# The products of probabilities and v, per head on 64 columns of the array

### What is the reference?

```python
scores = cap * np.tanh(scale * np.matmul(q, k.transpose(0, 1, 3, 2)) / cap)
scores = scores - np.max(scores, axis=-1, keepdims=True)
attn = np.exp(scores)
attn = attn / (np.sum(attn, axis=-1, keepdims=True) + 1e-09)
x = np.matmul(attn, v)                       # to (B * S, H * D)
x = (1 / (1 + np.exp(-(x @ w_gate)))) * (x @ w_val) @ w_out
h = x @ w_in
return (h * np.cos(h)) @ w_out2
```

### What was edited?

Each chunk's product of a head uses only its own 64 columns of v and writes its own 64 partitions of the bank; chunk 3 stays one matmul over all columns. Four products of chunks 0 and 1 of both heads go in the third step of a pair, those of chunk 2 and 3 in the fourth; the first and second step have none. The waits for both heads stand together ahead of the first product.

```diff
-            def times_v_alone(pr, d, half):
+            def times_v_alone(pr, half):
+                out = o_alone(pr)
                 if half == 0:
-                    for x in (TILES * pr + t for t in ((2, 3) if d == 0 else (4, 6))):
-                        e.wait_ge(*copied(x))
-                    e.wait_ge(s_v0ld[d], 16 * (pr + 1))
-                    if d == 0:
-                        e.wait_ge(*normalised(min(TILES * (pr + 1), ALONE * TILES - 1)))
-                    if d == 0 and pr >= 2:
+                    for t in (2, 3, 4, 6):
+                        e.wait_ge(*copied(TILES * pr + t))
+                    for d in range(2):
+                        e.wait_ge(s_v0ld[d], 16 * (pr + 1))
+                    e.wait_ge(*normalised(min(TILES * (pr + 1), ALONE * TILES - 1)))
+                    if pr >= 2:
                         e.wait_ge(s_x, pr - 1)
-                for c in (0, 1) if half == 0 else (2, 3) if d == 1 else (2,):
-                    m = e.matmul(o_alone(pr)[:, 0:S], v_whole[d][:, c, :, :].rearrange("p a d -> p (a d)"),
-                                 pt_alone[pr % 2][:, c, d * S:(d + 1) * S], start=(d == 0 and c == 0), stop=(c == CH))
+                for c in (0, 1) if half == 0 else (2,):
+                    for d in range(2):
+                        m = e.matmul(out[D * d:D * (d + 1), 0:S], v_whole[d][:, c, d, :],
+                                     pt_alone[pr % 2][:, c, d * S:(d + 1) * S], start=(c == 0), stop=False, skip_group_check=True)
+                        if c == 2 and d == 0:
+                            m.then_inc(s_pv, 1)
                 if half == 1:
-                    m.then_inc(s_pv, 1)
+                    e.matmul(out[:, 0:S], v_whole[1][:, CH, :, :].rearrange("p a d -> p (a d)"),
+                             pt_alone[pr % 2][:, CH, S:2 * S], start=False, stop=True, skip_group_check=True).then_inc(s_pv, 1)
@@
                 i, r = divmod(m - NG - 2, NG)
-                if 0 <= i < PAIRS:
-                    times_v_alone(i, r // 2, r % 2)
+                if 0 <= i < PAIRS and r >= 2:
+                    times_v_alone(i, r - 2)
```

### What did one profiled run look like?

The page is one execution under the profiler, slowest core; times in us unless marked ns, Lnnn a source line. Parts: engine busy times, 40 slices in busy tenths (PEclk is TensorE's granted clock), DMA queues, the critical chain, the costliest instruction groups (busy, mean ns, idle before and its releaser), DMA issues.

```text
span 1186.7 us, 16923 instructions
## 1 busy us (share of the span) xinstructions
PE 1170.4 (99%) x5763; PEld 1058.3 (89%) x5763; DVE 758.7 (64%) x1354; ACT 643.3 (54%) x1179; POOL 718.5 (61%) x598
## 2 busy tenths in 40 slices
PE   7999999999999999999999999999999999999998
PEld 5769999899999989998999999999999998988898
DVE  8951148887774277876666787884123276779972
ACT  8941146567551366656655476664333445667641
POOL 7978967889954336663645756634589668660000
PEclk9999999999999999999999999999999999999999
DMA  4569996777655778888768788877665561324543
GB/s 159 159 234 316 317 310 218 267 236 238 221 201 196 248 231 252 258 251 255 238 233 273 250 243 261 257 232 205 227 213 209 213 224 67 120 73 149 180 130 115
DMA packets 127863, 257.50 MB, mean 217 GB/s; under 512 B 49824, under 2 KB 59808, under 8 KB 127776
## 3 DMA queue, kind: packets, MB, share of 16 engines
q1 hardware_dynamic: 124176, 250.89, 65.3%
q10 hardware_dynamic: 3600, 5.51, 1.3%
HBM read 187.99 MB, written 52.69 MB: 203 GB/s over the span
## 4 chain that ended last, share of the span: by engine, by line
PE 80%; DVE 8%; ACT 5%; issue 2%; POOL 2%; SPq 1%; DMA 1%; ACTq 0%
PE acc L1268 20%; PE acc L1267 20%; PE acc L1269 20%; PE s_ps L1164 3%; PE s_ps L1165 3%; PE acc L1219 2%; PE acc L1418 2%; PE acc L1420 2%; PE acc L1419 2%; DVE scratch L2344 2%; PE t_ps L1239 2%; ACT scratch L1831 2%; ACT scratch L1829 1%; DVE t_ps L2342 1%; PE t_ps L1241 1%
## 5 line engine op out<-in xcount | busy, mean ns | idle before, releaser
L908 POOL TENSOR_TENSOR w_lo<-w_lo_whole,w_hi 128x768 fp32r<-128x768 f32 (+1 forms) x100 | 195.0, 1954 | 31.1 <-ACT w_hi L1675 25.7
L1267 PE MATMUL acc<-x_hi,w_hi 128*128 128x448 f32 x576 | 211.3, 367 | 0.0
L1268 PE MATMUL acc<-x_lo,w_hi 128*128 128x448 f32 x576 | 210.9, 366 | 0.0
L1269 PE MATMUL acc<-x_hi,w_lo 128*128 128x448 f32 x576 | 210.8, 366 | 0.0
L1267 PE MATMUL acc<-h_hi,w_hi 128*128 128x448 f32 x480 | 176.9, 369 | 0.0
L1268 PE MATMUL acc<-h_lo,w_hi 128*128 128x448 f32 x480 | 175.5, 366 | 0.0
L1269 PE MATMUL acc<-h_hi,w_lo 128*128 128x448 f32 x480 | 175.3, 365 | 0.0
L908 POOL TENSOR_TENSOR pt_lo<-pt_lo_whole,pt_hi 128x1344 fp32r<-128x1344 f32 x24 | 74.7, 3114 | 127.6 <-ACT pt_hi L1591 127.6
L1267 PEld LDWEIGHTS acc<-x_hi,w_hi 128*128 128x128 f32 x576 | 108.2, 188 | 9.6 <-issue 0.2
L1268 PEld LDWEIGHTS acc<-x_lo,w_hi 128*128 128x128 f32 x576 | 108.2, 188 | 9.6 <-issue 0.2
L1269 PEld LDWEIGHTS acc<-x_hi,w_lo 128*128 128x128 f32 x576 | 108.2, 188 | 9.3
(11 more groups left out here) (310 smaller groups left out, 2849.9 us busy)
## 6 DMA issues: line engine op xcount, KB each, us to landing
w_lo<-w_pair SPq DMA_DIRECT2D x96, 384.0 KB, 4.0
w_lo_whole<-w SPq DMA_DIRECT2D x88, 384.0 KB, 3.9
w_hi<-w_pair SPq DMA_DIRECT2D x72, 384.0 KB, 4.4
w_pair<-w_lo SPq DMA_DIRECT2D x52, 384.0 KB, 4.6
qk_in_whole<-qk SPq DMA_DIRECT2D x37, 512.0 KB, 6.5
w_pair<-w_hi SPq DMA_DIRECT2D x36, 384.0 KB, 5.1
w_lo<-w_pair SPq DMA_DIRECT2D x21, 512.0 KB, 4.8
w_hi_whole<-w SPq DMA_DIRECT2D x21, 512.0 KB, 4.0
```

Source lines behind the costliest of these rows:

```text
L908: return e.tensor_tensor(out, whole, f32(hi), ALU.subtract)
L1267: e.matmul(out[:, 0:S], w_hi[u % HI][:, wb, :], a_hi[:, kb, :], start=first, stop=False)
L1268: e.matmul(out[:, 0:S], w_hi[u % HI][:, wb, :], a_lo[:, kb, :], start=False, stop=False)
L1269: return e.matmul(out[:, 0:S], w_lo[u % LO][:, wb, :], a_hi[:, kb, :], start=False, stop=last)
```

### What were the times without the change?

| | |
|---|---|
| median of three runs | 1186.11 us (1185.4 to 1187.66) |
| profiled execution | 1188.53 us, span in the trace 1186.7 us |
| TensorE matmuls (PE) busy | 1170.4 us, 99% of the span |
| VectorE (DVE) / GpSimd (POOL) / ScalarE (ACT) busy | 758.7 / 718.5 / 643.3 us |
| products with v of the alone pairs (L1219) | 84 records, 23.2 to 81.7 us, 540 ns each |

### What happened to the run time?

The edit cost 1.1% of the run time.

The changed kernel takes 1200.49 us (median of five, 1198.51 to 1202.47) against 1186.11 us before: a ratio of 1.0111, with an interval of 1.0098 to 1.0124. By the medians it is 14.4 us slower, by the ratio about 13.2 us. The profiled execution is the fastest of the five, 1198.51 us with a span of 1196.7 us, while the one of before, 1188.53 us, lies above all its timed runs; the two spans are only 10.0 us apart.

What follows compares the result with a forecast made beforehand. TensorE was taken to set the pace, with VectorE and ScalarE right behind: at most 9 us saved over six pairs, cut by VectorE's room, bunching and a near-zero tail to 1 to 2 us, giving 1184.8 us, range 1180.5 to 1189.

Steps and rivals of the forecast that it cites:

- the sum: Whole kernel: up to 9 us saved on TensorE over six pairs, mostly not kept, leaving 1 to 2 us saved.
- TensorE's passes: Alone pairs: 14 passes of 0.375 us, 5.25 us a pair, become 3.75 us if the halves overlap, 1.5 us less.
- the room on the other engines: Alone pairs: VectorE's mean of 9.01 out of 9.50 us leaves 0.49 us per window, about 2.5 us over five periods.
- the tail: Last pair: all products wait 1.06 us for the last copies, then save 1.5 us; gain near nothing.
- The open step: Products of two heads side by side: whether both column halves work at once, unshown; if so, 1.5 us less per pair.
- a pair's period: Alone pairs on TensorE: taken as 57.77 - 48.42 = 9.35 us, of which 14 passes are 5.25 us.
- The 9.5 us windows: Profile stretches in the alone pairs: TensorE busy 9.50 of 9.50 us, VectorE 9.17 and 8.85, ScalarE 9.30 and 8.87.
- the other engines would keep most of the gain: Alone pairs: of at most 9 us saved on TensorE, VectorE's room allows about 2.5 us over five periods.
- the bunching that the prediction named: Steps of a pair: two hold 1.88 us of products each and two hold none, which takes some gain back; not sized separately.
- The way named to the slower side: Halves do not overlap: 5.25 us per pair bunched, tail 1.06 us later, about 0.5 us lost per pair, 1190 us; slower 0.22.
- the forecast gain: Whole kernel: 1 to 2 us saved, to 1184.8 us; faster by over 0.2% given 0.36.

### Why was the prediction wrong?

The prediction was 1184.8 us with a range of 1180.5 to 1189; the kernel took 1200.49.

**The main cause was not in the sum at all: v comes late.** The step that failed is the wait for v: the prediction priced TensorE's passes, the room on the other engines and the tail, and put the loads of v at nothing, without a reason. The change let both v buffers go only at the end of a pair, while the queue issues its loads in order, so that v of head 1 stood behind weights (and, in the pair before last, q and k). TensorE stood 3.01 and 6.16 us for v in the last two pairs, and the passes right behind these waits ran at a granted clock of 0.50 and 0.55: eight took 3.19 us against 1.66 in an undisturbed pair, twelve took 4.31 us against 2.40 with v on time. With a second buffer for v alone the changed kernel took 1189.68 us, a ratio to before of 1.0023 instead of 1.0111, while the same buffer brought the kernel before nothing (1.0005). The first layer then started at 83.67 us instead of 94.64: that is 10.97 of the 12.95 us by which the change had put it off (81.69 us before). The waits and the slow passes add up to more, 12.6 us, because some of it is there with v on time too: a wait of 1.35 us for copies in place of the one for v, and eight passes in 2.58 us. With one buffer, but the load of head 1's v right behind that of head 0, the kernel took 1190.75 us. And the products moved to the new steps but left on all 128 columns took 1207.88 us, with 6.8 us of waits for v: the move causes the wait, not the columns.

**The open step, whether the halves overlap, came out better than assumed.** The prediction gave the eight passes of a pair's first two chunks five slots of 0.375 us, 1.88 us, if the halves overlap. From the timeline of the changed kernel's TensorE, a pair that did not wait for v:

```profile
51.77 1.72 PE L1221 MATMUL acc<-h_hi_whole,v_hl_whole 128*64 128x448 f32 x8 [0.82 <-ACT h_hi_whole L1576]
53.43 0.55 PE L1185 MATMUL t_ps<-ident,h_lo_whole 128*128 128x128 f32 x3
...
55.25 0.97 PE L1221 MATMUL acc<-h_hi_whole,v_hl_whole 128*64 128x448 f32 x4
56.15 1.02 PE L1226 MATMUL acc<-h_hi_whole,v_hl_whole 128*128 128x448 f32 x2
57.01 0.49 PE L1185 MATMUL t_ps<-ident,h_lo_whole 128*128 128x128 f32 x3
```

Eight passes, with the products alternating between the halves, take 1.66 us; four passes on one half, with the 64-column products left in the old four steps, took 1.65 us. That is a full factor of two. A pair's products hold TensorE 1.66 + 0.90 + 0.86 = 3.42 us instead of 14 x 0.375 = 5.25, where 3.75 was predicted. The Trainium skill says on the page TensorEngine Tiling (Array Packing), Key Properties, that different tiles can load weights and multiply in parallel; these rows agree. The same section of the Trainium skill says that changing the tiling mode drains TensorE. The cost of the form in the old steps fits that: four passes took 1.65 us instead of 1.50, the period of a pair went from 11.25 to 12.47 us and the time to 1192.06 us. That a drain is the cause, no run shows.

**The period was misread.** The prediction took a pair's period as 9.35 us, from a product at 48.42 us to one at 57.77. The later row was cut by the window of the query: in the whole timeline it lies inside a group of four passes that begins at 57.02 and belongs to another step. From the transpose of one tile to the same of the next pair it was 11.25 us:

```profile
41.63 0.27 PE L1187 MATMUL t_ps<-ident,h_lo_whole 128*64 128x128 f32 x1
...
52.88 0.27 PE L1187 MATMUL t_ps<-ident,h_lo_whole 128*64 128x128 f32 x1
...
57.02 1.67 PE L1219 MATMUL acc<-h_hi_whole,v_hl_whole 128*128 128x448 f32 x4
```

The gain per pair on TensorE did not hang on this number, but two others did: the products' share of TensorE, and VectorE's room. The 9.5 us windows are no whole pairs either, and 0.49 us of room in 9.5 us is 0.58 us in a pair.

**That the other engines would keep most of the gain was right, and in the change nothing was left of the rest.** With 1.5 us of products left out and nothing moved, the period fell from 11.25 to about 10.5 us, so about 0.7 us a pair was to be had, near the 0.58. In the changed kernel with the second buffer it fell by nothing: 30.70 to 41.92, 11.22 us. There TensorE waited about 1.2 us a pair, and 2.0 once near the end, for VectorE's copies in the steps without products (8.1 us in all), and VectorE still stood 1.9 us in three pairs for the transposes. This fits the bunching that the prediction named; how much of it the dearer 64-column form takes was not taken apart.

**The tail was near.** That all products of the last pair would wait for the copies of the last tiles was priced at 1.06 us; with v on time this wait was 1.35 us. In the traces with the second buffer the first layer still started 2.43 us later with the change than without (83.67 against 81.24 us), and this comes in the last two pairs. TensorE stood 2.02 us for a copy, and behind that wait the eight passes ran at a granted clock of 0.63 and took 2.58 us. With one buffer and both loads of v together a wait of 2.03 us at the same place left the clock at 1.00, and the eight took 1.70 us; from the end of the wait to the last transpose of the last pair it was 6.05 us there and 7.59 us with the second buffer. By this comparison the lower clock is about 1.5 of the 2.43 us. Why the clock fell in one run and not in the other stays open.

**The way named to the slower side was the wrong one.** It was that the halves do not overlap, with 1190 us. They overlap, and the kernel is slower than that. Nor does the forecast gain come with v on time: that kernel took 1189.68 us, above the predicted range.

One thing stays open: the profiled spans differ by 10.0 us, while the first layer starts 12.95 us later, so some 3 us come back later. A step of the layers on ScalarE that ran at 205.7 us before is 11.5 us later in the changed kernel, one at 497.7 us is 10.7 us later and one at 674.9 us 9.8 us later; what gives the time back was not followed.

### What carries over to other kernels?

When work is moved later in an engine's order, list every buffer that it frees and look at what waits for that release: here a load that stood in a queue which issues in order held up all behind it, and the loads then came in one burst. Before pricing a saving on the engine that seems to set the pace, leave the work out in one run and read the period: with three engines at 93 to 94% of a pair, 1.5 us of TensorE was worth 0.7. Products that use half of the array's columns paid here only where neighbours lay on different halves; alone they cost a little more than full ones (1.65 us against 1.50 for four passes).

### What did the hardware show that was not expected?

- f32 products on the two column halves, issued one after the other, overlapped completely: eight passes over 448 columns in 1.66 us, against 1.65 us for four on one half.
- 64-column products without a neighbour on the other half are slower than 128-column ones: 1.65 us against 1.50 us for four passes, and 1.2 us more per pair for four groups of them.
- A wait on TensorE can cost again behind it: after waits of 3.01 and 6.16 us for v the next passes took 3.19 us instead of 1.66 and 4.31 instead of 2.40, at a granted clock of 0.50 and 0.55. Not every wait does: after 2.02 us the clock fell to 0.63 in one run, after 2.03 us at the same place it stayed at 1.00 in another.
